# The last three expert blocks finish their tokens from PSUM, and the start of the routed stage is reordered

## The diff under test

The number of the last blocks is reordered: expert 7's first 384 rows (`TAIL` = 3 blocks) always come last, and expert 7's remaining rows, if any, just before them. The last three blocks no longer store their output to `sorted_y`. A small table (`row_meta`: token, weight, the token's other row, its weight) is scattered by GpSimd and read back, the other row of each token is gathered and scaled beforehand (`tail_base`), VectorE computes `weight * PSUM + tail_base`, and an indirect DMA scatters the result to the output. All 12 tiles are gathered, summed and stored while these blocks run; the three scatters wait until those stores are done, since they overwrite rows.

The seam is rebuilt: block 0 gets its own buffers for the split hidden layer and block 1 another PSUM bank for its output, so that the transposes of block 1 stand between the passes of block 0's output layer; ScalarE takes `softplus(2)` and the splits earlier; the scatter of the last tokens' rows moves in GpSimd's order from ahead of the second weight piece to between the two operations of the first.

```diff
+TAIL = 3
+SLOTS = 35
...
-            with engine.Fori(3, SURE) as n:
+            with engine.Fori(3, SURE - TAIL + 1) as n:
                 body(n)
-            final = engine.value_load(filled[0:1, 0:1], min_val=SURE - 1, max_val=SLOTS - 1)
-            with engine.Fori(SURE, SLOTS) as n:
-                with engine.If(n <= final):
+            first_tail = engine.value_load(filled[0:1, 0:1], min_val=SURE - TAIL, max_val=SLOTS - TAIL)
+            with engine.Fori(SURE - TAIL + 1, SLOTS - TAIL + 1) as n:
+                with engine.If(n <= first_tail):
                     body(n)
-            return final
+            return first_tail
...
-            over_slots(sp, following)
+            load(over_slots(sp, following) + 2)
+            sp.wait_ge(meta_written, 16 * TT)
+            sp.dma_start(tail_meta[:], rows_of[0:LIMIT, :].rearrange("(b p) n -> p b n", p=P)).then_inc(meta_loaded, 16)
...
-                    if isinstance(d, int) and d == 1 and piece == 1:
-                        pool.wait_ge(place_ready, 3)
-                        scatter(3)
                     if isinstance(d, int) and d == 1 and piece == 2:
-                        pool.wait_ge(sh_ready, 2)
+                        pool.wait_ge(sy_ready, 1)
                     pool.wait_ge(e_split, d * 8 + 2 * piece)
                     rounded(pool, one, high[:, at], raw[piece % 2][:]).then_inc(e_split, 1)
                     if piece < 3:
                         load_piece(d, piece + 1)
                     elif not last:
                         load_piece(d + 1, 0)
+                    if isinstance(d, int) and d == 1 and piece == 0:
+                        pool.iota(meta[:, :, 0].rearrange("p (b i) -> p b i", b=B), pattern=[[S, B], [1, QT]], base=0,
+                                  channel_multiplier=QT,
+                                  allow_small_or_imprecise_dtypes=True).then_inc(spare_ready, 1)
+                        pool.iota(spare[:], pattern=[[1, TT]], base=LIMIT, channel_multiplier=TT,
+                                  allow_small_or_imprecise_dtypes=True).then_inc(spare_ready, 1)
+                        pool.wait_ge(place_ready, 3)
+                        scatter(3)
...
+            pool.wait_ge(level_ready, 1)
+            pool.wait_ge(blanked, 16)
+            for tile in range(TT):
+                pool.indirect_dma_start(rows_of, bass.IndirectOffsetOnAxis(ap=meta_place[:, tile:tile + 1], axis=0),
+                                        meta[:, tile, :], None).then_inc(meta_written, 16)
...
-            pool.wait_ge(level_ready, 1)
-            before_last = pool.value_load(below[0:1, 0:1], min_val=TT, max_val=SLOTS)
-            final = pool.value_load(filled[0:1, 0:1], min_val=SURE - 1, max_val=SLOTS - 1)
-            for i, written in enumerate((before_last * 16, final * 16 + 16)):
-                pool.wait_ge(y_written, written)
+            lower_done = pool.value_load(below[0:1, 0:1], min_val=6, max_val=SLOTS - TAIL)
+            sixth_done = pool.value_load(sixth[0:1, 0:1], min_val=7, max_val=SLOTS - TAIL)
+            first_tail = pool.value_load(filled[0:1, 0:1], min_val=SURE - TAIL, max_val=SLOTS - TAIL)
+            def weigh(i):
                 pool.tensor_tensor(weight[:, i, :], share[:, 0, i, :], share[:, 1, i, :],
                                    ALU.add).then_inc(rows_written, 1)
-                pool.wait_ge(rows_written, i + 1)
+                pool.wait_ge(rows_written, 2 * i + 1)
+            def fetch(i):
                 for tile in range(TT):
                     pool.indirect_dma_start(got(i, tile), None, ys,
                                             bass.IndirectOffsetOnAxis(ap=level[:, i, tile:tile + 1], axis=0)
-                                            ).then_inc(fetched[tile], 16)
+                                            ).then_inc(fetched[i][tile], 16)
+            pool.wait_ge(y_written, lower_done * 16)
+            weigh(0)
+            fetch(0)
+            pool.wait_ge(tail_index, 2)
+            pool.wait_ge(y_written, sixth_done * 16)
+            pool.tensor_tensor(last_row[:], over[:], over[:], ALU.add).then_inc(rows_written, 1)
+            pool.wait_ge(rows_written, 2)
+            for b in range(TAIL):
+                pool.indirect_dma_start(tail_base[:, b, :], None, ys,
+                                        bass.IndirectOffsetOnAxis(ap=tail_lower[:, b:b + 1], axis=0)
+                                        ).then_inc(tail_fetched, 16)
+            pool.wait_ge(y_written, first_tail * 16)
+            weigh(1)
+            fetch(1)
+            pool.wait_ge(out_written, 16 * TT)
+            for b in range(TAIL):
+                pool.wait_ge(tail_done, b + 1)
+                pool.indirect_dma_start(out, bass.IndirectOffsetOnAxis(ap=tail_token[:, b:b + 1], axis=0),
+                                        tail_out[:, b, :], None, bounds_check=ROWS - 1,
+                                        oob_is_err=False).then_inc(tail_written, 16)
...
+            def out_pass(n, k, par):
+                high, low = (s0hh, s0hl) if isinstance(n, int) and n == 0 else (shh, shl)
+                to = psQ[0] if isinstance(n, int) and n == 1 else ps_y
+                a, w = ((high, e2h), (high, e2l), (low, e2h))[k]
+                for c in range(FK):
+                    mm = pe.matmul(to[:], a[:, c, :], weight_at(w, par, c // 4 * 4096 + c % 4 * DM),
+                                   start=k + c == 0, stop=k == 2 and c == FK - 1)
+                if k == 2:
+                    mm.then_inc(sy_ready, 1)
...
             hidden_pass(0, 0, 0, 0)
+            hidden_pass(0, 0, 1, 0)
             for c in range(KC):
                 turn(3, c)
-            hidden_pass(0, 0, 1, 0)
-            logits(3, 0)
-            logits(3, 1)
             hidden_pass(0, 0, 2, 0)
-            logits(3, 2)
-            logits(3, 3)
+            for c in range(KC):
+                logits(3, c)
             hidden_pass(0, 1, 0, 0)
             turn_back(3)
             hidden_pass(0, 1, 1, 0)
             hidden_pass(0, 1, 2, 0)
             turn_h(0)
             turn_x(1)
-            expert_hidden(1)
+            pe.wait_ge(x_lo, 2)
+            pe.wait_ge(sh_taken, 2)
+            for k in range(3):
+                hidden_pass(1, 0, k, 0)
             rank(2)
-            expert_out(0)
+            for k in range(3):
+                hidden_pass(1, 1, k, 0)
+            pe.wait_ge(first_w2_lo, 2)
+            pe.wait_ge(sh_lo, 2)
+            out_pass(0, 0, 0)
+            out_pass(0, 1, 0)
             turn_h(1)
-            expert_out(1)
+            out_pass(0, 2, 0)
+            pe.wait_ge(sh_lo, 4)
+            out_pass(1, 0, 0)
+            out_pass(1, 1, 0)
             turn_x(2)
+            out_pass(1, 2, 0)
             pe.wait_ge(tables_ready, 1)
             expert_hidden(2)
...
-            expert_out(over_slots(pe, slot))
+            first_tail = over_slots(pe, slot)
+            def tail_hidden(b):
+                n = first_tail + b
+                pe.wait_ge(x_lo, n + 1)
+                pe.wait_ge(sh_taken, n * 2)
+                for half in range(2):
+                    for k in range(3):
+                        hidden_pass(n, half, k, 1)
+            def tail_row(b):
+                pe.wait_ge(sh_lo, (first_tail + b) * 2 + 2)
+                if b == 0:
+                    pe.wait_ge(sy_taken, first_tail + 1)
+                else:
+                    pe.wait_ge(tail_done, b)
+                for k, (a, w) in enumerate(((shh, e2h), (shh, e2l), (shl, e2h))):
+                    for c in range(FK):
+                        mm = pe.matmul(ps_y[:], a[:, c, :], weight_at(w, 1, c // 4 * 4096 + c % 4 * DM),
+                                       start=k + c == 0, stop=k == 2 and c == FK - 1)
+                mm.then_inc(tail_ready, 1)
+            pe.wait_ge(e_split, 8 * E2)
+            tail_hidden(1)
+            turn_x(first_tail + 2)
+            tail_row(0)
+            turn_h(first_tail + 1)
+            tail_hidden(2)
+            tail_row(1)
+            turn_h(first_tail + 2)
+            tail_row(2)
...
             take_logits(3)
+            softplus(2)
             relu_half(0, 1)
-            softplus(2)
             slot_x_high(1)
             slot_h_high(0)
             take_ratio(2)
             relu(1)
+            slot_h_high(1)
             take_y(0)
-            slot_h_high(1)
+            slot_x_high(2)
             take_y(1)
-            slot_x_high(2)
             act.wait_ge(tables_ready, 1)
             relu(2)
...
-            take_y(over_slots(act, slot))
-            for i in range(TT):
-                act.wait_ge(fetched[i], 32)
-                act.activation(got(0, i), got(0, i), ACT.Copy, scale=weight[:, 0, i:i + 1]).then_inc(scaled, 1)
+            first_tail = over_slots(act, slot)
+            def scale(*tiles):
+                for i in tiles:
+                    act.wait_ge(fetched[0][i], 16)
```

(130 more changed lines are left out.)

21 lines of the change are left out of this document (12 added, 9 removed).

## The computation

```python
def _moe2_ref(x, w_gate, w_noise, noise, w1, w2):       # x: 1536 x 512, 8 experts, hidden 1024
    noisy_logits = x @ w_gate + np.log1p(np.exp(x @ w_noise)) * noise
    top2 = the two largest noisy_logits of each token
    top2_w = softmax of those two
    for e in range(E):
        for k in range(2):
            mask = top2[:, k] == e
            h = np.maximum(x[mask] @ w1[e], 0.0)
            out[mask] += top2_w[mask, k, None] * (h @ w2[e])
    return out
```

## Baseline

| what | value |
|---|---|
| median of 3 runs | 1257.29 us (1256.64 to 1258.45) |
| the profiled execution: its own time, its span | 1257.86 us, 1256.3 us |
| TensorE matmul busy | 1180.2 us, 94% |
| VectorE, ScalarE, GpSimd busy | 535.7, 419.5, 585.7 us (43, 33, 47%) |
| chain that ended last: share of TensorE | 70% |
| share of it in the blocks' hidden and output layers (`sl_psH`, `sl_psY`) | 12% and 12% |

### Profiler output for the unedited kernel

How to read it: one execution, slowest core, us unless ns; L and a number is a source line. 1 busy time by engine, 2 the same in 40 slices (tenths; PEclk the granted TensorE clock), 3 DMA queues, 4 the chain that set the end, 5 groups by cost and what they waited for, 6 DMA issues and landing times.

```text
span 1256.3 us, 19748 instructions
## 1 busy us (share of the span) xinstructions
PE 1180.2 (94%) x6254; PEld 1038.7 (83%) x6255; DVE 535.7 (43%) x1153; ACT 419.5 (33%) x855; POOL 585.7 (47%) x294
## 2 busy tenths in 40 slices
PE   5999999996999999999999999997899999999991
PEld 4888888985999999999999998985678888888871
DVE  5999999995222222222222223446341111111112
ACT  2888888884111111111111112222122222222222
POOL 4255454445542222213040405035785996996713
PEclk9999999998999999999999999998899999999996
DMA  4333333230963131221000101023443443443426
GB/s 121 75 94 80 80 90 92 68 108 20 392 234 148 47 110 65 89 116 56 11 33 33 34 34 68 1 109 126 156 137 109 143 153 134 146 144 131 129 91 209
DMA packets 49643, 132.42 MB, mean 105 GB/s; under 512 B 6720, under 2 KB 12864, under 8 KB 46528
## 3 DMA queue, kind: packets, MB, share of 16 engines
q1 hardware_dynamic: 34384, 83.62, 21.0%
q0 software_dynamic: 11184, 40.90, 9.6%
q10 hardware_dynamic: 4032, 7.34, 1.6%
HBM read 73.77 MB, written 44.30 MB: 94 GB/s over the span
## 4 chain that ended last, share of the span: by engine, by line
PE 70%; DVE 2%; POOL 1%; ACT 1%; DMA 1%; issue 1%; ACTq 0%; POOLq 0%; DVEq 0%
PE m_psH L1101 21%; PE m_psY L1118 21%; PE sl_psH L1267 12%; PE sl_psY L1321 12%; PE sl_psT L1304 2%; PE sl_psX L1294 1%; POOL m_raw L1088 1%; PE rt_psQ L1154 0%; DMA m_rest<-sorted_y,rt_level 0%; DVE rt_level L1677 0%; DVE rt_u L1579 0%; PE rt_psX L1142 0%; DVE rt_levelf L1674 0%; DVE sl_hl L1749 0%; POOL m_rest L1088 0%
## 5 line engine op out<-in xcount | busy, mean ns | idle before, releaser
L1369 ACT ACTIVATE m_hh<-m_psH 128x384 fp32r<-128x384 f32 x128 | 63.0, 492 | 442.7 <-PE m_psH L1101 442.7
L1101 PE MATMUL m_psH<-x,m_w1h 128*128 128x384 f32 x1024 | 200.8, 337 | 4.4 <-PEq L131 4.4
L1101 PEld LDWEIGHTS m_psH<-x,m_w1h 128*128 128x128 f32 x1024 | 180.9, 189 | 7.1 <-issue 4.7
L1510 DVE SCALAR_TENSOR_TENSOR m_hl<-m_psH,m_hh 128x384 fp32r<-128x384 f32 x128 | 71.4, 558 | 203.7 <-ACT m_hh L1369 203.7
L1521 DVE SCALAR_TENSOR_TENSOR acc<-m_psY,m_gates,acc 128x512 f32<-128x512 f32 x84 | 63.0, 750 | 146.6 <-PE m_psY L1118 145.6
L91 POOL TENSOR_TENSOR m_w1h<-m_w1raw,one 128x2048 fp32r<-128x2048 f32 x8 | 28.8, 3601 | 190.1 <-PE m_psH L1101 176.7
L1101 PE MATMUL m_psH<-x,m_w1l 128*128 128x384 f32 x512 | 110.0, 336 | 0.0
L1118 PE MATMUL m_psY<-m_w2h,m_hh 128*128 128x512 f32 x384 | 103.9, 392 | 0.0
L1118 PE MATMUL m_psY<-m_w2l,m_hh 128*128 128x512 f32 x384 | 103.3, 391 | 0.0
L1118 PE MATMUL m_psY<-m_w2h,m_hl 128*128 128x512 f32 x384 | 102.9, 390 | 0.0
L370 POOL TENSOR_TENSOR acc<-olow,rnorm 64x384 f32 (+1 forms) x32 | 32.3, 1008 | 144.5 <-DVE olow L677 144.5
(11 more groups left out here) (243 smaller groups left out, 2218.6 us busy)
## 6 DMA issues: line engine op xcount, KB each, us to landing
m_raw<-in_moe_w POOLq DMA_DIRECT2D x27, 1024.0 KB, 5.8
sorted_x<-zero SPq DMA_DIRECT2D x6, 4096.0 KB, 16.9
m_w1raw<-in_moe_w SPq DMA_DIRECT2D x8, 1024.0 KB, 5.0
m_w2raw<-in_moe_w SPq DMA_DIRECT2D x8, 1024.0 KB, 6.4
sl_xrow<-sorted_x SPq DMA_DIRECT2D x28, 256.0 KB, 2.7
sorted_y<-sl_y ACTq DMA_DIRECT2D x28, 256.0 KB, 2.0
k<-kN SPq DMA_DIRECT2D x32, 192.0 KB
m_raw<-in_moe_w SPq DMA_DIRECT2D x5, 1024.0 KB, 5.1
```

The lines of the kernel that those rows point to most:

```text
L1101: mm = pe.matmul(psH[fc % 2][:, 0:HALF], w[u][:, c, fc * P:(fc + 1) * P], x[:, b * KC + c, cols], start=n + c == 0, stop=n == 2 and c == K ...
L1369: act.activation(hh[g % 2][:, fc, :], psH[fc % 2][:, 0:HALF], ACT.Relu).then_inc(h_hi, 1)
L1510: dve.scalar_tensor_tensor(hl[g % 2][:, fc, :], psH[fc % 2][:, 0:HALF], 0.0, f(hh[g % 2][:, fc, :]), ALU.max, ALU.subtract).then_inc(h_lo, 1)
```

## Forecast, written ahead of the run

The prediction took TensorE to bound the routed stage except at the end and the seam. With 19 us less at the end and 6 to 7 us at the seam, it forecast 1231 us, between 1224 and 1239.

## On the chip

New time over old: 0.9855, so faster.

The changed kernel took 1238.52 us (median of 4 runs, 1237.76 to 1239.57) where the kernel before took 1256.97 us: a ratio of 0.9855, 95% interval 0.9841 to 0.9869, so 18.45 us less. The profiled execution has a span of 1236.1 us (before 1256.3 us). The two traces divide the 20.2 us between those spans as follows.

| stretch | before, us | after, us | difference |
|---|---|---|---|
| start to the dense stage (attention, not touched) | 309.58 | 307.11 | -2.5 |
| dense stage and seam, to block 3's output layer | 620.15 | 618.97 | -1.2 |
| from there to the end | 326.57 | 310.02 | -16.5 |

A forecast was written before the change was run, and what follows sets the result against it.

The forecast's parts named there:

- The end: After the last matmul: all twelve gathers move under the last blocks, ending near 1237 instead of 1256.3 us, 19 us less.
- its last term: At the very end: three scatters to the output go after the stores, 3.75 us of issue and some 3 us to land.
- the work on TensorE would stay the same: Whole kernel: the change leaves TensorE's work unchanged; no time was put on it.
- The seam: TensorE waits 7.24 us there for a late VectorE split; the new order was to save 6 to 7 us.
- the one on GpSimd: At the seam: GpSimd scatters where it subtracted for 4.51 us beside a small VectorE operation; some 4.5 us back.
- The matmuls behind the first wait: Seam: matmuls no longer at half rate (2.08 us for four), together with earlier splits, 2 to 4 us more.
- The longer ordering of rows: At the seam: gives back about 2 us and may meet GpSimd's weight splits anew.
- The strongest way to the other side: GpSimd's added scatters delay next experts' weights every turn, final scatters queue behind late stores: about 1261 us; chance of slower 0.02.

## Afterwards

### Why the prediction came out as it did

The forecast was 1231 us (1224 to 1239), 26 us less; measured were 1238.5 us, 18.45 us less. The direction was right, and the time lies at the upper edge of the range. The main cause of the measured gain is the end: the twelve gathers, the scalings, the sums and the stores run under the last blocks, and from the last matmul to the end of the span it takes 11.2 us instead of 27.1 us. With the old seam and the new end alone the kernel took 1243.2 us, 13.7 us less than before.

- The end was put at 19 us less; 15.9 us of gain stand behind the last matmul. The mechanism was right, and its last term was sized too small: once the twelve stores are done, three scatters go, with 3.75 us of issue and 3 us until the program ends. The stores landed 1.7 us behind the last matmul (forecast 1.2 us), and the issue took 3.65 us. But 1.3 us passed between the last landing and the first scatter, which the forecast left out, and 4.6 us instead of 3 us between the end of the last scatter's issue and the end of the span.
- That the work on TensorE would stay the same held for its sum. TensorE stands 2.35 us ahead of the last three blocks, on its way through seven passes of a loop that do nothing (with the loop cut to the blocks that exist, the gap was gone); it has this back at the last output layer, whose wait and 24 matmuls together became 2.8 us shorter.
- The seam was put at 6 to 7 us, although the terms named for it (4.5 us, 2 to 4 us, less 2 us) add up to 4.5 to 6.5 us. In the trace the dense stage and the seam became 1.2 us shorter. Putting the old seam back beside the new end made the kernel 4 to 5 us slower, of which its trace shows 1.8 us in the seam; the rest is not shown to be the seam's.
- The step that failed is the one on GpSimd: it would scatter where it had subtracted, so that the 4.5 us would come back for which a small VectorE operation was held, that is, lengthened until the GpSimd operation beside it ended. They came back at that place (the held operation fell from 4.99 to 0.40 us, TensorE's wait from 7.24 to 1.48 us). But the subtraction was only moved, into the making of the tables that say which expert owns which block, where it held a cast of 36 numbers for 5.17 us and TensorE for 5.61 us. The prediction named a new meeting only for the ordering of rows (the chain of VectorE operations that works out where each token's rows lie) and put no time on it.
- The other terms of the seam missed too. The matmuls behind the first wait were to leave half rate, and did not: four took 2.07 us, before 2.08 us, against 1.07 us in an undisturbed stretch. The longer ordering of rows was put at 2 us; before block 4 TensorE's wait grew by 1.6 us, and the matmuls behind it took 1.7 us more.
- That the cause of the 5.61 us is GpSimd and not the longer chain of operations was shown by letting the subtraction wait for the tables: the wait fell to 0.58 us. The kernel was slower by it all the same (1242.6 us), because the ordering of rows was then held by four of GpSimd's operations instead of two, and TensorE waited 10.34 us there.
- The strongest way to the other side, GpSimd's added scatters of the small table delaying the weights of the next experts, was half right. In the changed kernel no wait for weights shows. With both waits of TensorE at the seam nearly taken away (the subtraction behind the tables, and VectorE's two splits moved into the ordering of rows) the dense stage and the seam were 9.5 us shorter than in the changed kernel, but TensorE then waited 5.58 us for expert 2's weights and 1.67 us for a later expert's, and the kernel took 1239.6 us.
- The forecast took these scatters for a cost alone. They are worth 15 to 16 us where they stand: moved behind the weight splits of four more experts, with all else as in the changed kernel, the time was 1253.6 us. They wait for the ordering of rows, and so GpSimd cannot begin the next expert's split beside it. With the new seam and the old end, which has no such wait, the kernel was slower than the one before (1262.1 us, ratio 1.0034). That the scatters stood where they kept the two engines apart was luck, as far as the prediction goes: it gave no reason why the new seam should be safe from such meetings.
- Not tried was a wait of GpSimd for the ordering of rows without the scatters behind it, so whether the wait alone does it is open. The times of the kernels with a changed seam scatter by 1 to 12 us from execution to execution; what sets this is shown by no run, though two traces of one of them differ most at the ordering of rows.

On what holds VectorE: at the seam the operations that lengthen from some 0.2 us to between 2 and 5 us are those on small tiles in SBUF that run beside a GpSimd split, while VectorE's splits that read PSUM keep their time (1.27 us for two beside a GpSimd operation of 3.60 us). The Trainium skill, page "SBUF — State Buffer", section "Who interferes with whom", says that a VectorE instruction with two SBUF inputs, or a copy, cast or tensor_scalar in a two-port mode, shares a port pair with GpSimd, and that one of the two blocks fully until the other is done. The traces agree: a held operation ends with the GpSimd operation beside it (the cast of 36 numbers took 5.17 us and ended at 884.67 us, the subtraction took 4.52 us and ended at 884.63 us), however little it works on. In which mode the held casts ran, no trace shows.

### What to carry to other kernels

In these runs each meeting of a chain of short dependent VectorE operations with a long GpSimd operation cost some 2 to 5 us, until that GpSimd operation ended, and moving either engine's work moved the meeting. So cost such a chain against all that GpSimd does in that stretch, or let GpSimd wait until the chain is done: one such wait took TensorE's wait there from 5.61 to 0.58 us, but only to lengthen the next one. A wait that looks like a cost can be what keeps two engines apart: see what it holds back before you move it. At the end of a kernel, work that only the last block needs can be as small as one sum and one scatter, if everything else is gathered while that block still computes; then count the landing of the stores that the scatter has to wait for, and the time from the last scatter to the end.

### What was not expected of the hardware

- 28 operations on at most 192 elements per partition were busy 13.5 us when two of them were held by GpSimd operations, and 44.2 us beside a whole row of GpSimd operations; there, between one held operation and the next, only one to four got through.
- A loop whose passes are skipped on TensorE still took 2.35 us for seven of them, with nothing else to wait for.
- After a wait of 2.61 us TensorE's granted clock was 0.56 for the next 3.2 us, near the lower of its two levels (1.2 and 2.4 GHz), and 1.00 behind, and the 24 matmuls took 7.36 us instead of 5.50 us: this wait cost more than its length. Not every wait does, and not each time: after the gap of 2.35 us ahead of the last blocks the clock was 1.00 in the changed kernel's trace, and 0.76 for 7.2 us in that of the new end with the old seam.

```profile
918.30:921.50 3.20, 3.20 (x8) 2.56 (x9) 0.93 (x2) 0.00 (x0) 2.32 (x3) 0.56 0.02 1
922.70:932.00 9.30, 9.30 (x47) 7.70 (x46) 0.69 (x1) 2.00 (x4) 7.07 (x8) 1.00 0.20 30
```

These two lines are the windows of the changed kernel: length, then busy time of TensorE, its weight loads, VectorE, ScalarE and GpSimd, the granted clock, the DMA share and GB/s.
